# Attention, expert and token-mixing kernel: token rows stored in two steps, second expert's weights loaded earlier, sine half mixed first

**Profiler page.** One profiled execution on the slowest core, in us unless ns is written; L12 is line 12 of the kernel. 1 busy time (PEld: TensorE's weight loads), 2 busy tenths in 40 slices (PEclk: granted clock), 3 DMA queues, 4 the chain that ended last, 5 costly groups with the idle time before them and its releaser, 6 DMA issues.

```text
span 537.5 us, 9414 instructions
## 1 busy us (share of the span) xinstructions
PE 505.5 (94%) x3416; PEld 440.9 (82%) x3416; DVE 276.6 (51%) x632; ACT 197.0 (37%) x413; POOL 108.6 (20%) x114
## 2 busy tenths in 40 slices
PE   9799999755999999999999899988999999999997
PEld 9677888555999999999899799976888878888886
DVE  4578788673212333333524421368997585555243
ACT  2788887411113232314414411435454232222010
POOL 4798771002122221212212111000000000000000
PEclk9899999956999999999999999999999999999999
DMA  8535417187512828273974700060000000000012
GB/s 337 204 113 168 169 51 308 59 296 280 180 39 70 363 85 355 97 325 133 390 310 143 295 23 20 12 227 0 1 0 2 0 1 20 21 20 21 20 55 83
DMA packets 19129, 71.16 MB, mean 132 GB/s; under 512 B 2702, under 2 KB 2702, under 8 KB 14864
## 3 DMA queue, kind: packets, MB, share of 16 engines
q1 hardware_dynamic: 16304, 63.88, 31.4%
q0 software_dynamic: 2640, 6.30, 3.3%
q10 hardware_dynamic: 144, 0.44, 0.2%
HBM read 62.49 MB, written 10.49 MB: 136 GB/s over the span
## 4 chain that ended last, share of the span: by engine, by line
PE 76%; DMA 9%; DVE 6%; issue 4%; ACT 4%; SPq 1%; POOLq 0%; DVEq 0%; POOL 0%; ACTq 0%
PE ps L1304 42%; PE ps L1333 19%; DMA w_sb<-in_w_experts 4%; PE ps L1236 3%; PE ps L1219 3%; PE ps L1199 3%; PE ps L1159 2%; PE ps L1174 2%; DMA x_rows<-x_tok 2%; ACT prob L646 2%; DMA xin<-x_rows,token_at 1%; PE ps L1320 1%; PE ps L1405 1%; DMA x_tok<-y_rows 1%; SPq L499 1%
## 5 line engine op out<-in xcount | busy, mean ns | idle before, releaser
L1333 PEld LDWEIGHTS ps<-xT,w_sb 128*128 128x128 f32 x1024 | 117.7, 193 | 4.1 <-issue 2.8
L1333 PE MATMUL ps<-xT,w_sb 128*128 128x128 f32 x1024 | 118.3, 277 | 2.0 <-DMA w_sb<-in_w_experts 2.0
L1038 DVE SCALAR_TENSOR_TENSOR hT_lo<-ps,hT_hi 128x512 fp32r<-128x512 f32 x32 | 22.1, 690 | 100.7 <-ACT hT_hi L700 100.4
L1047 DVE TENSOR_TENSOR w_lo<-w_sb,w_hi 128x1024 fp32r<-128x1024 f32 x32 | 37.0, 1219 | 39.8 <-ACT w_hi L711 39.8
L1304 PE MATMUL ps<-w_hi,hT_hi 128*128 128x512 f32 x128 | 51.2, 400 | 0.0
L646 ACT ACTIVATE prob<-raw,row_min 128x256 f32<-128x256 f32 (+1 forms) x96 | 45.9, 480 | 14.3 <-DVE row_min L895 14.3
L1304 PE MATMUL ps<-w_hi,hT_lo 128*128 128x512 f32 x128 | 49.9, 390 | 0.0
L1304 PE MATMUL ps<-w_lo,hT_hi 128*128 128x512 f32 x128 | 49.9, 390 | 0.0
L700 ACT ACTIVATE hT_hi<-ps 128x512 fp32r<-128x512 f32 x32 | 19.1, 597 | 81.6 <-PE ps L1333 81.6
L704 ACT COPY yout<-ps 128x512 f32<-128x512 f32 x16 | 9.4, 585 | 84.8 <-PE ps L1304 84.8
L895 DVE CUSTOM_DVE_ANT_0 raw<-ps,levels 128x256 f32<-128x256 f32 (+1 forms) x96 | 32.7, 395 | 6.5 <-issue 4.0
(11 more groups left out here) (174 smaller groups left out, 946.4 us busy)
## 6 DMA issues: line engine op xcount, KB each, us to landing
w_sb<-in_w_experts SPq DMA_DIRECT2D x32, 1024.0 KB
v_sb<-in_vx SPq DMA_DIRECT2D x8, 640.0 KB, 4.0
q_raw<-in_q SPq DMA_DIRECT2D x8, 384.0 KB, 6.3
x_rows<-x_tok SPq DMA_DIRECT2D x2, 1536.0 KB, 8.3
x_tok<-y_rows SPq DMA_DIRECT2D x12, 256.0 KB, 5.4
out_x<-o_sb SPq DMA_DIRECT2D x12, 256.0 KB, 2.0
k_raw<-in_kx SPq DMA_DIRECT2D x7, 432.0 KB, 4.8
wtr<-in_w_tok_rT SPq DMA_DIRECT2D x6, 384.0 KB
```

The costliest lines, as they stand in the source:

```text
L1038: dve.scalar_tensor_tensor(hT_lo[:, part, :], ps[:, 1 + half, :].rearrange("p (c q) -> p c q", c=4), 0.0, hT_hi[:, part, :].bitcast(F32), ...
L1047: dve.tensor_tensor(quarter(w_lo, par, q), quarter(w_sb, par, q), w2_hi_quarter(q).bitcast(F32), ALU.subtract).then_inc(s_w2_lo, 1)
L1333: last = pe.matmul(ps[:, 1 + half, f * P:(f + 1) * P], w_sb[:, par, c // 2, j:j + P], xT[:, c, :], start=(c == 0), stop=(c == DC - 1))
```

**Old kernel.**

| what | value |
|---|---|
| median of 3 runs | 537.25 us (537.14 to 539.13) |
| the profiled execution: its own time, its span | 539.36 us, 537.5 us |
| mean granted clock of TensorE | 0.977 of full speed |
| PE busy | 505.5 us, 94% of the span |
| DVE, ACT, POOL busy | 276.6, 197.0, 108.6 us |
| granted clock, 112 to 120 us | 0.50 |
| DMA, 110 to 118 us | 364 GB/s |
| DMA, 102 to 110 us | 9 GB/s |
| attention ends, last group written to `x_tok` | about 109 us |
| loop over the experts' tiles | 131 to 343 us |
| mixing and last product | 367 to 535 us |

**Computes.**

```python
# attention: B, H, S, D = 2, 8, 768, 64, n_global 8, n_local 96
scores = q @ k.T / sqrt(D) - slope[h] * dist          # masked to 8 global keys and a band of 96
a = softmax(scores)
x = (a @ v) as [B, S, H * D]                           # D_model = 512
# experts: E, F = 8, 1024
logits = x @ w_gate
e = argmax(logits[s]), or the expert of the token before where sigmoid(x @ w_local) >= 0.5
x = softmax(logits)[e] * (relu(x @ w1[e]) @ w2[e])
# token mixing
theta = x @ w_theta
zr, zi = x * cos(theta), x * sin(theta)
y = einsum('ts,bsd->btd', w_tok_r, zr) + einsum('ts,bsd->btd', w_tok_i, zi)
u = x + y
out = u + relu(u @ w_ch)
```

**Modification.** The sync engine stores heads 0 to 6 of all rows (448 of 512 columns) once `s_x_done` is 14, then waits for the last bias of attention and queues the second expert's weights, and after `s_x_done` is 16 it stores head 7 (64 columns, so 256 bytes of each row). GpSimd waits for the four stores and the map directly before the gather, with its register work ahead of the wait. In mixing, the sine half is made, rounded, split and mixed before the cosine half, each half with its own waits; 2 pi is split into two terms where there were three, so the angle takes one operation less on DVE.

```diff
@@ -54,8 +54,8 @@
 RESET_AT = -1.5 * 2.0 ** -23
 ARENA_KB = 207
 MAGIC = 1.5 * 2.0 ** 23
-TWO_PI_HI, TWO_PI_MID = 6.28125, 0.0019350051879882812
-TWO_PI_LO = 2 * np.pi - TWO_PI_HI - TWO_PI_MID
+TWO_PI_HI = 6.28125
+TWO_PI_LO = 2 * np.pi - TWO_PI_HI
 PI_BELOW = 3.1415925
 HALF_PI = float(np.float32(np.pi / 2))
 
@@ -502,11 +502,18 @@
             sp.wait_ge(s_rest_in, 16)
             sp.wait_ge(s_x_done, 1)
             expert_weights(0, 0)
-            sp.wait_ge(s_x_done, PAIRS // GROUP)
-            for b in range(B):
-                sp.dma_start(x_rows.rearrange("(b i p) d -> b p i d", b=B, p=P)[b],
-                             x_tok[:, b * QT:(b + 1) * QT, :]).then_inc(s_x_out, 16)
+            def rows_of_heads(first, last):
+                cols = slice(first * DH, last * DH)
+                for b in range(B):
+                    sp.dma_start(x_rows.rearrange("(b i p) d -> b p i d", b=B, p=P)[b, :, :, cols],
+                                 x_tok[:, b * QT:(b + 1) * QT, cols]).then_inc(s_x_out, 16)
+
+            sp.wait_ge(s_x_done, 2 * (H - 1))
+            rows_of_heads(0, H - 1)
+            sp.wait_ge(s_raw, B * PAIRS)
             expert_weights(1, 1)
+            sp.wait_ge(s_x_done, 2 * H)
+            rows_of_heads(H - 1, H)
 
             sp.wait_ge(s_m_xin, 32)
             sp.dma_start(wth[:], w_theta.rearrange("(c p) d -> p c d", p=P)).then_inc(s_wth_in, 16)
@@ -576,11 +583,11 @@
             pool.wait_ge(s_x_done, PAIRS // GROUP)
             pool.memset(xin[:], 0.0).then_inc(s_cleared, 1)
             pool.wait_ge(s_cleared, 1)
-            pool.wait_ge(s_map, 1)
-            pool.wait_ge(s_x_out, 16 * B)
             pool.sem_inc(s_row_in, 1)
             pool.sem_inc(s_row_seen, 1)
             last_row = pool.to_reg(TOKENS - 1)
+            pool.wait_ge(s_map, 1)
+            pool.wait_ge(s_x_out, 2 * 16 * B)
             pool.indirect_dma_start(xin[:], None, x_rows, bass.IndirectOffsetOnAxis(ap=token_at[:, 1:2], axis=0),
                                     bounds_check=last_row, oob_is_err=False).then_inc(s_m_xin, 16)
             pool.wait_ge(s_slot_ready, 1)
@@ -724,15 +731,17 @@
 
                 act.wait_ge(s_e_rr, n + 1)
                 wait(act, s_e_z, 2 * n)
+                act.activation(trig[:, 1, :], ang[:, n % 2, :], ACT.Sin).then_inc(s_e_trig, 1)
                 act.activation(ang_a[:], ang[:, n % 2, :], ACT.Abs).then_inc(s_e_ang, 1)
-                act.activation(trig[:, 1, :], ang[:, n % 2, :], ACT.Sin).then_inc(s_e_trig, 1)
+                z_high(n, 1)
                 act.wait_ge(s_e_ang, n + 1)
                 act.activation(trig[:, 0, :], ang_a[:], ACT.Sin, scale=-1.0, bias=half_pi[:, 0:1]).then_inc(s_e_trig, 1)
-
-            def z_high(n):
-                act.wait_ge(s_e_z, 2 * (n + 1))
+                z_high(n, 0)
+
+            def z_high(n, part):
+                act.wait_ge(s_e_z, 2 * n + 2 - part)
                 wait(act, s_e_y, QT * (n - 1))
-                act.copy(z_hi[:, n % 2, :, :], z[:]).then_inc(s_e_zh, 1)
+                act.copy(z_hi[:, n % 2, part, :], z[:, part, :]).then_inc(s_e_zh, 1)
 
             def u_high(n):
                 act.wait_ge(s_e_tu, n + 1)
@@ -771,7 +780,6 @@
                     weights_high(m + 1)
                 if m < NT:
                     rotation(m)
-                    z_high(m)
             for n in range(QT, NT):
                 u_high(n)
 
@@ -1064,15 +1072,15 @@
 
             def rotate(n):
 
-                dve.wait_ge(s_e_trig, 2 * (n + 1))
-                wait(dve, s_e_zl, n)
-                for m in range(2):
-                    dve.tensor_tensor(z[:, m, :], x_tok[:, n, :], trig[:, m, :], ALU.mult).then_inc(s_e_z, 1)
-                if n + 3 < NT:
-                    weigh(n + 3)
-                dve.wait_ge(s_e_z, 2 * (n + 1))
-                dve.wait_ge(s_e_zh, n + 1)
-                low(z_lo[:, n % 2, :, :], z[:], z_hi[:, n % 2, :, :]).then_inc(s_e_zl, 1)
+                wait(dve, s_e_zl, 2 * n)
+                for k, part in enumerate((1, 0)):
+                    dve.wait_ge(s_e_trig, 2 * n + k + 1)
+                    dve.tensor_tensor(z[:, part, :], x_tok[:, n, :], trig[:, part, :], ALU.mult).then_inc(s_e_z, 1)
+                    if part == 0 and n + 3 < NT:
+                        weigh(n + 3)
+                    dve.wait_ge(s_e_z, 2 * n + k + 1)
+                    dve.wait_ge(s_e_zh, 2 * n + k + 1)
+                    low(z_lo[:, n % 2, part, :], z[:, part, :], z_hi[:, n % 2, part, :]).then_inc(s_e_zl, 1)
 
             def x_low(n):
                 dve.wait_ge(s_e_xh, n + 1)
@@ -1092,7 +1100,6 @@
                 a = ang[:, n % 2, :]
                 ins = dve.scalar_tensor_tensor(a, ang_k[:], -TWO_PI_HI, th, ALU.mult, ALU.add)
                 then(ins)
-                then(dve.scalar_tensor_tensor(a, ang_k[:], -TWO_PI_MID, a, ALU.mult, ALU.add))
                 then(dve.scalar_tensor_tensor(a, ang_k[:], -float(TWO_PI_LO), a, ALU.mult, ALU.add))
                 dve.tensor_scalar(a, a, PI_BELOW, -PI_BELOW, ALU.min, ALU.max).then_inc(s_e_rr, 1)
 
@@ -1376,24 +1383,24 @@
                 exact(ps[:, theta_bank(n), :], [((x2T_hi[:, n % 2, c, :], x2T_lo[:, n % 2, c, :]), (wth_hi[:, c, :], wth_lo[:, c, :]))
                                     for c in range(DC)], True, True).then_inc(s_e_th, 1)
 
-            def mix(n, part):
+            def mix(n, half):
 
                 b, j = n // QT, n % QT
+                part = 1 - half
                 w_hi, w_lo = ((wtr_hi, wtr_lo), (wti_hi, wti_lo))[part]
-                if part == 0:
-                    pe.wait_ge(s_e_zl, n + 1)
-                    if b == 0:
-                        pe.wait_ge(s_w_lo, n + 2)
+                pe.wait_ge(s_e_zl, 2 * n + half + 1)
+                if half == 0 and b == 0:
+                    pe.wait_ge(s_w_lo, n + 2)
                 for i in range(QT):
-                    if part == 0 and n == 0 and i == theta_bank(1):
+                    if half == 0 and n == 0 and i == theta_bank(1):
                         pe.wait_ge(s_e_rr, 2)
-                    if part == 0 and n == QT:
+                    if half == 0 and n == QT:
                         pe.wait_ge(s_e_u, i + 1)
                     q = slice(i * P, (i + 1) * P)
                     last = exact(ps[:, i, :], [((w_hi[:, j, q], w_lo[:, j, q]),
                                                 (z_hi[:, n % 2, part, :], z_lo[:, n % 2, part, :]))],
-                                 part == 0 and j == 0, part == 1 and j == QT - 1)
-                    if part == 1:
+                                 half == 0 and j == 0, half == 1 and j == QT - 1)
+                    if half == 1:
                         last.then_inc(s_e_y, 1)
 
             def turn_u(n):
```

**Effect.** New time over old: 0.9942, so faster.

The changed kernel takes 535.46 us (median of 9 runs, 533.64 to 536.27) beside 538.3 us for the kernel before in the same series (536.43 to 539.85): a ratio of 0.9942, 95% interval 0.9922 to 0.9962, or 2.8 us less by the medians. The profiled execution took 535.81 us, with a span of 534.0 us where it was 537.5.

The account below looks back on a forecast made before the run. PE, busy 94% of the span, bounds the kernel, so only its waits pay: 537.25 less 1 (handover to the experts), 3.5 (second mixed tile) and 0.5 (change of batch) is 532.3, taken as 532.5 us, range 529.5 to 536.5.

Parts of the forecast that it names:

- the handover to the experts: Where PE starts on the gathered rows, at 129.00 us before: an earlier first store gains about 1 us.
- the places where PE waits: PE is busy 94% of the span, so the change pays only at the handover to the experts and in mixing.
- Mixing, 4.0 us forecast: Mixing stage: second tile 3.5 us earlier, plus 0.5 us saved at the change of batch.
- the first mixed tile: Start of mixing, at 366.93 us before: can start about 2 us earlier, as PE no longer waits for the cosine half.
- the late engine: Second mixed tile: it started 9.64 us after the first, though 36 matmuls take 8.2; DVE was late, and is no longer.
- the second tile: Mixing, at 376.57 us before: starts 3.5 us earlier, and behind it PE ran without gaps.
- The last term: Change of batch in mixing, near 434 us: the shorter angle saves another 0.5 us.
- head 7's small pieces wait behind the weights: Store before the gather: head 7 queues behind 2.75 and 4.2 MB to about 122 us; its pieces add 2 to 3 us.
- The gather: Handover to the experts: it starts near 125 us and, alone, lands near 128 us.
- The other side: Handover: head 7's pieces take 8 us, the gather lands 5 to 6 us later, half the mixing gain missing: 539 us; slower 0.04.

**Why the time came inside the range and one term had the wrong sign.**

**The sum.** The prediction was 532.5 us, 4.75 us below the 537.25 us then known, with a range of 529.5 to 536.5. The changed kernel took 535.46 us: inside the range, 3 us above the forecast, with a gain of 2.8 us over the kernel before in the same series. That is 2 us less than forecast, as the handover to the experts got longer and not shorter, and mixing gained 3.2 us and not 4.0. In the trace these two come to 2.2 us; attention and a load of `x_tok` were another 1.5 us shorter there, which isn't put down to the change.

**Where PE could gain.** The prediction looked only at the places where PE waits, two handovers and the change of batch. That was right: PE was busy 94% of the span before and after, and the loop over the experts' tiles moved by 0.15 us in the trace.

**Mixing, 4.0 us forecast.** This is the main cause of the measured 2.8 us: with the mixing part of the change alone the kernel took 534.59 us beside 537.73, 3.1 us less, and with the storing part alone 538.17 beside 537.73, no difference that the runs can tell. From the first angle product, the first mixed tile came 1.9 us earlier (forecast 2) and the second 3.1 us earlier (forecast 3.5): it now starts 8.43 us behind the first, where 8.2 were forecast. DVE was the late engine there, as the prediction said, and it lost a 0.70 us operation twice in a row ahead of the second tile: 1.4 of the 3.1 us, and 1.7 came from mixing the sine half first; with the shorter angle alone the kernel took 534.53 us beside 537.16, so most of the gain seems to be that one operation. The last term, 0.5 us less at the change of batch, is the part of the sum that mixing missed: the 0.6 us wait for `x_tok` there was gone, but behind the second tile an angle product now waited 0.34 us for its angle, and a set of transposes behind the change of batch took 0.63 us where it took 0.44. From the second tile to the end the changed kernel needed 160.9 us, as before; with the shorter angle and without the halves it was 160.1, so the saving was there and the halves took it back.

**The handover to the experts, 1 us less forecast: this step failed.** The forecast had the rows ready 1 us earlier than before. From the last matmuls of attention to the end of the first expert product it became 1.0 us longer (36.9 to 37.9 us); with the storing part alone the kernel took 538.17 us beside 537.73, too small a difference for the runs to tell. The prediction had the order of events right: head 7's small pieces wait behind the weights. They landed at 124.7 us, and the forecast had them there at 124 to 125. What it had too small is the rest. The gather was forecast to start near 125 and land near 128 us, 3 us for a transfer whose nearest measured one, a lone write of rows, took 2.28; GpSimd issued it 0.9 us behind the pieces, at 125.59 us, and it took 3.71 us, to 129.30 us. Attention had ended 0.4 us earlier in this execution, so against its end the rows came 0.7 us later than before. The first expert product then took 8.82 us and not 8.55, a term that the forecast didn't have. With head 7 stored ahead of the weights, its pieces landed in 3.1 us instead of 12.5, and the kernel took 531.27 us beside 537.16: the queueing behind the weights is what the early store's gain was lost to.

**What the prediction did not foresee.** The early store delays PE's own instructions. PE's first routing matmul started 3.6 us after DVE had its input ready, where before it was 0.67; two packets of instructions moved from between 104 and 105 us to between 107 and 108 us, into the midst of the store. With the second expert's weights loaded only after the first gather, the kernel took 531.9 us; with the first store also held until that matmul had run, the gap went back to 0.22 us and the kernel took 528.36 us. On this, the Trainium skill, Runtime: NRT & Kernel Launch, section Instruction fetch mechanics, says that a taken branch whose target isn't in the current 2-page window "forces a DMA fetch of the target page before execution can continue"; the trace agrees, as PE leaves the banded branch of attention just there and the packets come 2.4 us before the matmul. In the changed kernel the delay seems to have been hidden: head 7 was issued at 111.76 us behind weights that drained only at about 121.2 us, so 3 us earlier would have landed no earlier. That last point is argued from the trace; the changed kernel with its store held and its order kept was not tried.

**The other side.** The way to a slower kernel that the prediction named, small pieces that take 8 us and not 3, did not come about. Head 7's 1536 pieces landed 2.5 us after issue with the queues idle, and in the changed kernel they took about 3.5 us once the weights had gone (121.2 to 124.7 us).

**What to carry to other kernels.**

A store that is split to start early gains nothing if its last part is queued behind something that nobody waits for; the small urgent transfer goes first, and the bulk load after it, or after the gather that needs the queues. Whether the split is needed at all with the bulk load last was not tried: the fastest kernel here (528.36 us) held the early part back, and an unsplit store of 3.1 MB at 364 GB/s, issued at 109.0 us, would by an estimate land near 118 us, before the map was ready at 118.6. A transfer started early isn't free for engines that seem to be off the path: look at the packets of instructions in the DMA view and at waits put down to "issue" where an engine leaves a branch. In a chain of short dependent operations ahead of a matmul, counting how often one operation occurs before PE's next start gives its worth, as long as PE waits for the end of the chain: 0.70 us twice in a row and once at the change of batch was 2.1 us, and 2.6 were measured (1.5 to 3.2 by the interval).

**What the runs showed of the hardware.**

- Instructions came late beside a data transfer. With the store of rows running (355 GB/s, the queues 102% busy), two packets of instructions came 3 us later, and PE sat idle for 5.68 us with "issue" as the only reason. It was the same in all four kernels with the early store (idle 5.68 to 5.69 us) and in none of the others. That the packets are PE's is read from their timing: they came 4.9 to 5.3 us behind the start of attention's last 12 matmuls in those four and 1.6 to 1.9 us in the others, and PE's next matmul started 2.1 to 2.8 us behind them in all eight.
- One queue keeps its order. Head 7's transfers took 11.8 to 11.9 us (median) from issue to landing behind 4.2 MB of weights, and 2.5 to 2.7 us ahead of them. The Trainium skill, DMA: Bandwidth & Descriptors, section Queues, rings and completion order, says that each DMA engine takes its descriptors in ring order; the trace agrees, as the small pieces moved only from 121.2 us on, when the weights had gone.
- A gather of 128 rows took 3.7 us with the queues idle, 5.3 us beside the end of the 4.2 MB load and 7.3 to 8.1 us well inside it.
- The first expert product's 64 matmuls took 7.41 us where PE had been idle for 1.0 us or less ahead of the gathered rows, and 8.12 to 9.36 us where it had waited 3.7 to 5.7 us for them. The granted clock differs: in the changed kernel it had risen to 0.98 at 124 to 126 us, around the end of the filling matmuls at 125.2 us, was back at 0.50 of full speed (the 1.2 GHz level) from 128 us, with PE idle in between, and was 1.00 (the 2.4 GHz level) again only from 135 us. With the weights last it was 1.00 from 129 us on, as the filling matmuls ran right up to the gathered rows.
